# GpSimd's queue at the end of attention: the last tile's scaled queries ahead of the scatters of tiles 6 and 7

## The edit

In GpSimd's loop the iteration t first makes the scaled queries and keys of tile t + 1. Before, iteration 9 then scattered tiles 5 and 6, and iteration 10 tile 7. Now iteration 9 scatters tile 5 alone, and iteration 10, behind the scaled queries of tile 11, scatters tiles 6 and 7. The weight half that iteration 9 splits stays where it was, at its end.

```diff
             for t in range(TILES - 1):
                 scale_qk(t + 1, (t + 1) % RING, (t + 1) % 2)
-                if 4 <= t < TILES - 2:
+                if t >= 4:
                     scatter(t - 4)
-                if t == TILES - 3:
-                    scatter(t - 3)
                 if t == TILES - 2:
                     scatter(t - 3)
                     low_late(TILES - 4)
```

## The computation

```python
def _attn_ref(q, k, v, lam):            # per block of 64 positions
    intra = np.einsum('bhic,bhjc->bhij', qb, kb) * Dmask[None]
    intra = np.einsum('bhij,bhjd->bhid', intra, vb)
    inter = np.einsum('bhid,bhde->bhie', qb * lam_pow[None], kv_state)
    out[:, :, sl] = intra + inter
    kb_dec = kb * rev_pow[None]
    kv_state = lam_block * kv_state + np.einsum('bhsd,bhse->bhde', kb_dec, vb)
...
def _moe_ref(x, w_gate, w_local, w1, w2):
    fresh_e = int(np.argmax(logits[b, s]))
    e = fresh_e if s == 0 or local_gate[b, s] < 0.5 else prev_e
    h = np.maximum(x[b, s] @ w1[e], 0.0)
    out[b, s] = p[e] * (h @ w2[e])      # p: softmax of the logits
...
def _moe2_ref(x, w_val, conv_w, w_out): # gate: sigmoid of a causal convolution of 5 taps
    return gate * (x @ w_val) @ w_out
```

## Baseline

| what | value |
|---|---|
| time, median of 3 runs | 346.75 us (344.69 to 347.56) |
| the profiled execution, its own time | 346.34 us |
| the profiled execution, span | 344.5 us |
| TensorE matmuls busy | 334.2 us (97%) |
| VectorE busy | 229.3 us (67%) |
| ScalarE busy | 177.6 us (52%) |
| GpSimd busy | 81.7 us (24%) |
| DMA, mean over the span | 197 GB/s |
| mean granted TensorE clock | 0.995 of full speed |

### Its profile

One profiled execution on the slowest core, in us unless ns is written; L12 is line 12 of the kernel. 1 busy time (PEld: TensorE's weight loads), 2 busy tenths in 40 slices (PEclk: granted clock), 3 DMA queues, 4 the chain that ended last, 5 costly groups with the idle time before them and its releaser, 6 DMA issues.

```text
span 344.5 us, 6786 instructions
## 1 busy us (share of the span) xinstructions
PE 334.2 (97%) x2562; PEld 304.8 (88%) x2562; DVE 229.3 (67%) x505; ACT 177.6 (52%) x300; POOL 81.7 (24%) x79
## 2 busy tenths in 40 slices
PE   7899999699999999999999999999999999999996
PEld 7788888589989889899899898998999997889986
DVE  6567878667984826818629357277183899999910
ACT  2234666224735535627446357265373887577422
POOL 3645696854771000000000000000220660000000
PEclk9999999899999999999999999999999999999999
DMA  6999995235796693793664936937221450100112
GB/s 194 420 374 355 399 388 204 70 107 201 272 332 236 204 347 122 260 328 126 252 235 125 358 126 231 356 106 267 101 67 48 138 152 36 61 32 30 64 61 91
DMA packets 31676, 67.84 MB, mean 197 GB/s; under 512 B 3409, under 2 KB 3921, under 8 KB 31520
## 3 DMA queue, kind: packets, MB, share of 16 engines
q1 hardware_dynamic: 25760, 56.11, 45.7%
q0 software_dynamic: 2880, 7.14, 6.1%
q10 hardware_dynamic: 3008, 4.22, 3.3%
HBM read 55.08 MB, written 14.68 MB: 203 GB/s over the span
## 4 chain that ended last, share of the span: by engine, by line
PE 76%; DVE 7%; DMA 5%; issue 4%; POOL 4%; ACT 3%; POOLq 0%; SPq 0%; ACTq 0%; DVEq 0%
PE bank L1335 73%; POOL x_slots L567 2%; DMA qkv_sb<-qkv 2%; DVE w_raw L1266 2%; DMA x_slots<-zeros,empty_u 2%; PE bank L1489 2%; DVE w_sp L1230 1%; DMA x_in<-x_slots 1%; ACT w_raw L798 1%; POOL w_sp L534 1%; DVE w_sp L1047 1%; ACT w_raw L800 1%; DVE w_raw L1281 0%; PE bank L1535 0%; DVE h_sp L1142 0%
## 5 line engine op out<-in xcount | busy, mean ns | idle before, releaser
L1335 PE MATMUL bank<-w_sp,h_sp 128*128 128x512 f32 (+1 forms) x480 | 106.8, 381 | 0.4 <-DVE w_raw L1281 0.4
L1335 PEld LDWEIGHTS bank<-w_sp,h_sp 128*128 128x128 f32 x480 | 86.4, 188 | 17.0 <-DVE w_raw L1281 0.6
L1335 PE MATMUL bank<-x_sp,w_sp 128*128 128x256 f32 x768 | 93.6, 284 | 0.0
L1335 PEld LDWEIGHTS bank<-x_sp,w_sp 128*128 128x128 f32 x768 | 93.1, 192 | 0.5
L1047 DVE TENSOR_TENSOR w_sp<-w_raw,w_sp 128x1024 fp32r<-128x1024 f32 x64 | 75.5, 1222 | 10.8 <-ACT w_sp L656 10.4
L656 ACT ACTIVATE w_sp<-w_raw 128x1024 fp32r<-128x1024 f32 x68 | 68.4, 1056 | 13.6 <-PE bank L1335 13.6
L1142 DVE SCALAR_TENSOR_TENSOR h_sp<-bank,h_sp 128x512 fp32r<-128x512 f32 x32 | 22.1, 690 | 56.4 <-ACT h_sp L695 56.4
L695 ACT ACTIVATE h_sp<-bank 128x512 fp32r<-128x512 f32 x32 | 19.1, 597 | 46.5 <-PE bank L1335 46.5
L599 POOL DMA_INDIRECT x_all<-y_slots,early_u x3 | 3.9, 1287 | 143.6 <-DMA y_slots<-y_out 143.0
L1335 PE MATMUL bank<-w_sp 128*128 128x384 f32 x192 | 35.4, 338 | 0.1
L1335 PEld LDWEIGHTS bank<-w_sp 128*128 128x128 f32 x192 | 33.5, 188 | 1.3 <-DVE w_sp L1230 0.8
(11 more groups left out here) (168 smaller groups left out, 383.3 us busy)
## 6 DMA issues: line engine op xcount, KB each, us to landing
w_raw<-w SPq DMA_DIRECT2D x32, 1024.0 KB, 5.1
qkv_sb<-qkv SPq DMA_DIRECT2D x22, 512.0 KB, 8.7
x_in<-x_slots SPq DMA_DIRECT2D x7, 512.0 KB, 6.6
y_slots<-y_out ACTq DMA_DIRECT2D x7, 512.0 KB, 5.4
out<-x_in SPq DMA_DIRECT2D x11, 256.0 KB, 2.0
x_slots<-zeros SPq DMA_DIRECT2D x1, 1024.0 KB, 13.4
w_raw<-w_val SPq DMA_DIRECT2D x1, 1024.0 KB, 5.5
w_raw<-w_out SPq DMA_DIRECT2D x1, 1024.0 KB
```

Of the source, the lines that this page charges most:

```text
L1335: return nc.tensor.matmul(o, lhsT, rhs, start=start, stop=stop, skip_group_check=free)
```

## Timing with the edit

New time over old: 0.9926, so faster.

The changed kernel takes 343.34 us, the median of 7 runs (343.01 to 345.07), against 346.75 us before (now 7 runs too, 344.69 to 347.56). The ratio of the runs is 0.9926 with a 95% interval of 0.9897 to 0.9955: the kernel is faster, by 0.5 to 1.0%. That ratio is a gain of 2.6 us (1.6 to 3.6); the two medians lie 3.4 us apart, and the spans of the two profiled executions, 344.5 and 341.4 us, 3.1 us. Two single runs beside the experiments, one of 835.73 us and one of 1849.36 us where all others took 341 to 348 us, are in the slow state and left out of the ratios.

A forecast was written before the change was run, and what follows sets the result against it. TensorE gains 4.3 us (2.87 wait, perhaps 1.4 slow clock), but the last logits and expert 0's row load bound it to 2.6 to 3.6, likeliest 3.3: 346.75 - 3.3 = 343.4 us, range 342.0 to 345.8.

The forecast's parts named there:

- The wait for the queries: TensorE at tile 11, end of attention: queries done near 60.1 us, found ready at 61.12; removes 2.87 us.
- The clock: TensorE behind tile 11's query wait: granted clock 0.62 of 2.4 GHz over 4 us, perhaps 1.4 us removable.
- The limits that give back a part: Before expert 0's rows: last logits' sum only 3.6 us earlier, row load landing by 68.6; gain 2.6 to 3.6 us.
- The gain stays to the end: Behind expert 0's rows TensorE is busy nearly without a gap to the end, so the gain should stay.
- The danger that was named: Scatters 6 and 7 land later, TensorE waits for the row load, its clock falls: 350.5 us; slower by over 1% 0.06.

## Afterwards

### Why the prediction was right

**The main cause.** In GpSimd's program tile 11's scaled queries stood behind the scatter of tile 6 (its rows' way into the slot buffer), and that scatter could not start before VectorE had placed its pair of tiles: 2.99 us of waiting and 0.97 us of its own before the queries could go on. The change lets the queries pass it; they are ready 4.0 us earlier, TensorE's wait of 2.87 us for them is gone, and with it the low clock behind it. (The profile puts GpSimd's wait down to TensorE. The scatter itself waits in the program for its slots alone, and with the scatter moved directly behind the queries the profile names the slots too, for 1.30 us.) Either half of the change alone gains nothing: with the scatters early but the queries still late the kernel took 345.99 us (ratio to the kernel before 1.0006), with the queries early but tile 7's scatter still late 345.65 us (ratio 1.0002), with both early 343.34 us (ratio 0.9926). The queries remove the first wait; the scatter, which stays early although it now follows them, keeps a second wait, for the load of expert 0's rows, from taking the first one's place.

**The time.** Forecast were 343.4 us within 342.0 to 345.8; the median is 343.34. The largest chance was on a change within 1%, and the ratio of 0.9926 is one. That the median was hit to 0.1 us is luck. The gain was forecast as 3.3 us. By the ratio it is 2.6 us, by expert 0's first product 2.7; the medians' 3.4 us count from 346.75 us, while the same kernel took 345.87 and 345.94 us in later sessions, and the spans' 3.1 us contain 0.3 us of a wait that comes and goes between executions.

**The wait for the queries.** The forecast let the queries end near 60.1 us and TensorE find them ready; they ended at 59.96, and it did not wait. Right.

**The clock.** The forecast gave the low clock behind the wait 1.4 to 1.5 us. In the kernel with early scatters and late queries, products of zeros were put into the wait, so that only the clock and not the arrival of the queries changed: TensorE took up expert 0's rows 1.3 us earlier (69.42 against 70.76) and the median fell by 1.8 us. Right as a cost at TensorE, and apart from the wait: the forecast had 4.3 us for both. The next routing product starts 3.9 us earlier, at 63.56 instead of 67.45 us, and 0.45 us of that start is a new wait for VectorE's ranking, so 4.3 us did come free. Not all of it was to be had from the clock alone, though. The kernel before kept a mean clock of 0.999 or 1.000 in 8 of 30 runs of the later sessions, and these have a median of 345.5 us, against 345.9 us for the 20 at 0.994 to 0.995: 0.4 us. That fits a row load that, issued at 67.58 us and landing some 2.7 us later, would have held TensorE until about 70.3 us instead of 71.19 (an estimate from its rows; not tested). The Trainium skill, in "TensorE: Matmul & The Clock Gate", section "Part 1: The HAM clock gate", says that the throttled state is the default and activity releases it. The traces agree as to activity: 0.57 of full speed from 64 to 68 us behind the wait of 2.72 us, 1.00 in the same stretch with the wait filled by zeros.

**The limits that give back a part.** VectorE's sum of the last logits was forecast 3.6 us earlier and came 3.8 us earlier (65.64 against 69.46). The load of expert 0's rows was forecast to be issued at 65.0 us, to land by 68.6 and so to bound the gain at 2.6 us. It was issued at 65.52: scatter 7 started 2.7 us earlier, as thought, but took 4.1 us from its start to the issue of the load behind it, where it had taken 3.5. It landed sooner after its issue than the 3.6 us allowed, since the rows were taken up 2.7 us behind it; the two misses, 0.5 us and 0.9 us, partly cancel. So TensorE waited 0.94 us and took the rows up at 68.19 us, 3.0 us earlier, within the 2.6 to 3.6 forecast and a little under the likeliest 3.3, for which the forecast gave no sum. That this load was the limit was shown by moving the weight split behind the low parts, which puts the scatters earlier still: no wait for rows, rows at 66.93 us, and 341.58 us (ratio 0.9875). The Trainium skill, in "Perfetto Trace Analysis", section "Summary: the profiler window per engine type", says that the window of a DMA whose descriptors GpSimd makes ends with their making, and hides the data movement. The trace agrees: the row of scatter 7 ends at 62.41 us, the load that waits for its landing is issued at 65.52. Who adds up such rows underrates what hangs on them.

**The gain stays to the end.** It was forecast that TensorE, busy nearly without a gap behind this stretch, would carry the gain through. It did: expert 0's first product came 2.7 us earlier, and nothing of it was lost over the rest of the span.

**The danger that was named.** The forecast named as the strongest way to a slower kernel that the row load would come too late and the clock fall again in the wait for it, at a cost of some 5 us more than the gain, for 350.5 us. That sum does not come out: 5 us of loss on 346.75 are 351.75 us, and 5 us on the forecast 343.4 are 348.4. The mechanism is real, the size was far too large: with the early queries and a late scatter of tile 7, TensorE waited 3.1 us for the rows at a clock that fell to 0.56, and the median was 345.65 us, as before the change and not above. With that wait filled by zeros it was 344.75. The changed kernel stands close to this edge: 5 of its 7 runs took 343.0 to 343.7 us at a mean clock of 0.999 to 1.000, 2 took 344.9 and 345.1 us at 0.995. That lost clock, in some executions, in the short wait for the rows would fit this; filled with zeros, 4 runs took 342.4 to 343.1 us, all at 1.000, which agrees but is too few to show it.

### What to carry to other kernels

In an in-order queue that mixes work for a busy engine with work that waits for a late result, put the work that is ready first, and look which later transfer the delayed item releases: its lateness can be the next wait. Price a wait of TensorE by the granted clock behind it as well as by its length, here 2.87 us and another 1.3 us, and look whether the next limit lets that be seen: in the kernel before, runs that kept the full clock were only 0.4 us faster. Check a forecast that was hit against the ratio of runs taken side by side, not against one median. Where such a wait can't be removed, products of zeros put in it gave back 1.8 us and 0.9 us (of the medians) in two kernels here, behind waits of 2.72 and 3.11 us; behind the 0.94 us of the changed kernel no gain is shown.

### What the runs showed of the hardware that was not expected

- The landing of a scatter varied by over 1 us at the same place in the same order. From the start of scatter 7 to the issue of the load that waits for it went 4.08 us in the changed kernel and 2.76 us in the same kernel with three products of zeros behind it (61.27 to 64.03); with a late scatter 7, 3.81 and 2.78 us; before, 3.47. In the two kernels with early scatters and late queries and in the one with the split moved it was 2.75 or 2.76 us. What sets it was not tried and stays open. It moves the wait for the rows, so part of the spread between runs may be its work.
- The kernel before did not show the low clock in every run. In 8 of 30 runs of the kernel before, in the two later sessions, the mean clock was 0.999 or 1.000; in 20 it was 0.994 or 0.995, and in 2 it was 0.990. The profiled execution, with its wait of 2.87 us, is at 0.995; whether the wait in the 8 was as long is not on record.
- How long the clock stays low differs much more than the waits do. In windows of 1 us, the kernel before had a granted clock of 0.80 from 63 to 64 us, 0.50 in each of the next three, and 0.99 from 67 to 68 us, behind a wait of 2.87 us that ended at 63.99. With the wait of 3.11 us for the row load, which ended at 70.20, it was 0.75 from 68 to 69 us, 0.50 in each of the six windows from 69 to 75 us and 0.84 from 75 to 76 us, in an execution of 346.96 us; 6 of that kernel's 10 runs had a mean clock of 0.994 to 0.995 and took 345.0 to 345.7 us, the other 4 one of 0.989 to 0.990 and 346.7 to 347.5 us.
